# A normalising round moved from the end of a unit to its middle, in a mixture-of-experts kernel

**Trace summary.** One profiled execution on the slowest core, in us unless ns is written; L12 is line 12 of the kernel. 1 busy time (PEld: TensorE's weight loads), 2 busy tenths in 40 slices (PEclk: granted clock), 3 DMA queues, 4 the chain that ended last, 5 costly groups with the idle time before them and its releaser, 6 DMA issues.

```text
span 1936.6 us, 30597 instructions
## 1 busy us (share of the span) xinstructions
PE 1905.5 (98%) x10836; PEld 1794.8 (93%) x10836; DVE 1213.0 (63%) x2111; ACT 809.0 (42%) x1500; POOL 1297.1 (67%) x975
## 2 busy tenths in 40 slices
PE   8999999999999999999999999999999999999997
PEld 7888888888888889889899999999999999999996
DVE  4656556554465433455577777677677777776775
ACT  5644444444434444444433333334433343343332
POOL 2766566565677777778757667778766776676673
PEclk9999999999999999999999999999999999999999
DMA  9422122123667777777787777777777777777773
GB/s 255 118 75 66 55 71 70 56 66 124 235 230 251 254 250 250 254 246 251 261 289 240 221 232 235 239 224 229 226 236 245 230 241 215 235 236 236 225 238 102
DMA packets 306902, 388.01 MB, mean 200 GB/s; under 512 B 21152, under 2 KB 209728, under 8 KB 306752
## 3 DMA queue, kind: packets, MB, share of 16 engines
q1 hardware_dynamic: 306032, 386.03, 62.8%
q10 hardware_dynamic: 720, 0.03, 0.0%
HBM read 288.91 MB, written 97.07 MB: 199 GB/s over the span
## 4 chain that ended last, share of the span: by engine, by line
PE 95%; DVE 2%; DMA 1%; ACT 1%; issue 0%; SPq 0%; ACTq 0%; DVEq 0%
PE ps L1692 15%; PE ps L1694 15%; PE ps L1695 15%; PE ps L1758 8%; PE ps L1724 8%; PE ps L1760 8%; PE ps L1759 8%; PE ps L1723 8%; PE ps L1722 8%; PE ps L1586 1%; PE ps L1569 1%; DMA w2f<-w2c 0%; PE ps L1600 0%; PE ps L1789 0%; PE ps L1554 0%
## 5 line engine op out<-in xcount | busy, mean ns | idle before, releaser
L1692 PE MATMUL ps<-ring_parts,w1h 128*128 128x384 f32 x1552 | 521.4, 336 | 3.2 <-DVE hh L1213 2.8
L1695 PE MATMUL ps<-ring_parts,w1l 128*128 128x384 f32 x1552 | 519.0, 334 | 0.0
L1388 DVE TENSOR_TENSOR eacc<-ps,eacc 128x384 f32<-128x384 f32 x500 | 311.7, 648 | 224.6 <-PE ps L1760 224.5
L710 POOL TENSOR_TENSOR w1l<-raw,w1h 128x768 fp32r<-128x768 f32 x120 | 226.0, 1884 | 156.7 <-PE ps L1695 155.9
L1694 PE MATMUL ps<-x_parts,w1h 128*128 128x384 f32 x960 | 321.7, 335 | 0.0
L1692 PEld LDWEIGHTS ps<-ring_parts,w1h 128*128 128x128 f32 x1552 | 291.5, 188 | 19.6 <-issue 5.5
L1758 PE MATMUL ps<-gparts,w2f 128*128 128x384 f32 x896 | 304.4, 340 | 3.5 <-DVE eacc L1388 2.1
L1760 PE MATMUL ps<-gparts,w2f 128*128 128x384 f32 x896 | 299.8, 335 | 0.0
L1759 PE MATMUL ps<-gparts,w2f 128*128 128x384 f32 x896 | 299.7, 334 | 0.0
L1695 PEld LDWEIGHTS ps<-ring_parts,w1l 128*128 128x128 f32 x1552 | 291.3, 188 | 0.0
L1724 PE MATMUL ps<-w2p,hh 128*128 128x512 f32 x672 | 266.7, 397 | 0.0
(11 more groups left out here) (165 smaller groups left out, 3560.1 us busy)
## 6 DMA issues: line engine op xcount, KB each, us to landing
w2f<-w2c SPq DMA_DIRECT2D x448, 256.0 KB, 4.6
raw<-in_moe_w SPq DMA_DIRECT2D x192, 256.0 KB, 3.9
w1h<-w1c SPq DMA_DIRECT2D x64, 512.0 KB, 5.8
w1l<-w1c SPq DMA_DIRECT2D x64, 512.0 KB, 7.5
w2c<-w2p SPq DMA_DIRECT2D x96, 256.0 KB, 5.3
w1c<-w1h SPq DMA_DIRECT2D x32, 512.0 KB, 5.3
w1c<-w1l SPq DMA_DIRECT2D x32, 512.0 KB, 6.2
w2c<-t2h SPq DMA_DIRECT2D x32, 512.0 KB, 2.9
```

The source lines that it names most:

```text
L710: nc.gpsimd.tensor_tensor(w1l[:, u % 2, B22:T1, :].rearrange("p m c -> p (m c)"), r[:, KW:4 * KW], w1h[:, u % 2, B22:T1, :].rearrange("p m ...
L1388: nc.vector.tensor_tensor(dst, src, dst, ALU.add).then_inc(e_taken, 1)
L1692: nc.tensor.matmul(bank, wh, xh, start=(i in (M1, M5) or i == M2 and u <= FIRST_S) and kt == 0, stop=False, skip_group_check=True)
L1695: last = nc.tensor.matmul(bank, wl, xh, start=False, stop=kt == KH - 1, skip_group_check=True)
```

**Timings so far.**

| what | us |
|---|---|
| median of 3 runs | 1938.73 |
| lowest, highest | 1937.62, 1942.96 |
| profiled execution, its own time | 1938.42 |
| span of the profiled execution | 1936.6 |
| TensorE (PE) busy | 1905.5 (98%) |
| VectorE (DVE) busy | 1213.0 (63%) |
| ScalarE (ACT) busy | 809.0 (42%) |
| GpSimd (POOL) busy | 1297.1 (67%) |

**Reference program.**

```python
x = moe_w_out_of(leaky(attention(q, k, v, g_norm) @ moe_w_in))     # 2304 tokens x 512
logits = x @ w_gate                                                # 2304 x 8
P = np.exp(logits - logits.max())
for _ in range(8):
    P /= P.sum(1, keepdims=True) + 1e-09                           # rows
    P /= P.sum(0, keepdims=True) + 1e-09                           # columns
    P *= N / E
for e in range(E):
    out += P[:, e:e+1] * (np.maximum(x @ w1[e], 0.0) @ w2[e])      # 512 -> 1024 -> 512
```

**Patch.** Even rounds (r = 0, 2, 4, 6) stand behind M7 (i = 4) instead of M4 (i = 6). The bank holds M5's sums at that time, so the matrix product of ones does not start the bank anew: ScalarE first copies zeros (the columns of `wg` that are zero) into the spare columns, and the product adds to them. M3 of the same unit waits until the sums are copied, instead of the next unit's M1. VectorE copies the sums and scales the gate ahead of C12's sum; and in units of the experts it takes the second-layer tile 4 ahead of C21's low part.

```diff
-        COLUMNS_AT = {(GATE_UNIT + 1 + (r + 1) // 2, 6 if r % 2 == 0 else 2): r for r in range(ROUNDS)}
+        COLUMNS_AT = {(GATE_UNIT + 1 + (r + 1) // 2, 4 if r % 2 == 0 else 2): r for r in range(ROUNDS)}
...
                 nc.scalar.activation(m5s[:, :], side_bank(u), ACT.Copy).then_inc(snap, 1)
+                if (u, 4) in COLUMNS_AT:
+                    nc.scalar.activation(spare(u)[:, 0:EXPERTS], wg[:, 0, EXPERTS:2 * EXPERTS], ACT.Copy)\
+                        .then_inc(spare_zero, 1)
                 take_x2(u, 3)
...
                     block_sum(u, 1, M7, chain_bank(u), m5s[:, :], 3, c22[:, :])
+                take_columns(u, 4)
+                gates(u, 4)
                 take_sum(u, 3)
...
                     else:
+                        take_sum(u, 4)
                         take_rest(u, C21)
-                take_sum(u, 4)
-                gates(u, 6)
+                if mlp(u):
+                    take_sum(u, 4)
...
-                    if (u - 1, 6) in COLUMNS_AT:
-                        pe.wait_ge(cols_taken, COLUMNS_AT[u - 1, 6] + 1)
                 elif i == M2:
...
                 elif i == M3:
                     pe.wait_ge(snap, 3 * u + 3)
+                    if (u, 4) in COLUMNS_AT:
+                        pe.wait_ge(cols_taken, COLUMNS_AT[u, 4] + 1)
...
-                pe.wait_ge(side_lo, 2 * u + (1 if i == 2 else 2))
+                if i == 4:
+                    pe.wait_ge(spare_zero, (r + 2) // 2)
+                else:
+                    pe.wait_ge(side_lo, 2 * u + (1 if i == 2 else 2))
...
-                    nc.tensor.matmul(spare(u)[:, 0:EXPERTS], ones[:, :], cpart[:, :], start=True, stop=True)\
+                    nc.tensor.matmul(spare(u)[:, 0:EXPERTS], ones[:, :], cpart[:, :], start=i == 2, stop=True,
+                                     skip_group_check=True)\
                         .then_inc(cols_done, 1)
```

More of the change, by code:

```diff
@@ L230, in moe_program @@
         max_part = sem("max_part")
+        spare_zero = sem("spare_zero")
         max_turned = sem("max_turned")
```

**Predicted.** TensorE was taken to bound the kernel. From 1938.7 us, 2.4 us of waits for C11's low part go and perhaps 0.4 us of new waits come: 1936.7 us, with a range of 1933.5 to 1940.5 us.

**Effect.** Run time went up by 0.87%.

The changed kernel takes 1956.12 us (median of 4 runs, 1954.31 to 1959.61) beside 1939.08 us for the kernel before: the ratio is 1.0087 with a 95% interval of 1.0065 to 1.0108, so it is slower by about 17 us. The profiled execution took 1959.61 us, its span is 1957.8 us, 21.2 us more than before.

The account below looks back on a forecast made before the run.

Parts of the forecast that it names:

- the wait of the column product for C11's low part: On TensorE, behind a round left over on VectorE: 2.4 us in three units, 1.2 at most in one, should go.
- eight column products and the copy of zeros: The column sums stay on TensorE, about 0.39 us each; the copy is small and on ScalarE, not the limit.
- The size of 0.39 us for a column product: Each round's column sum on TensorE was put at about 0.39 us, two in a unit at 0.8 us.
- the 2.0 us by which a unit with two rounds was longer: 17.6 us against an ordinary 15.64: put down to two column sums, 0.8 us, and TensorE's idle 1.22 us before the first.
- VectorE would need 5.8 us behind M7: Block sum 0.6, column copy 0.2, round 3.3 and C12 1.7 us just fit beside TensorE's work, perhaps 0.4 us new waits.
- about 6.0 before the next M1: Behind M7, TensorE has three second blocks and two products, 5 of 13 blocks of 15.64 us, before needing C12's low part.
- the 3.3 us of the round: Length taken for the moved round on VectorE ahead of C12's sum, within the 5.8 us behind M7.
- an exposed round: In four units the 3.3 us round lies wholly ahead of M1: adds 13, takes back 2.4, 1949 us; slower had 0.05.

**Why the prediction was wrong.**

The main cause: the round (VectorE's scaling of the gate) that was moved ahead of C12's sum met a row of GpSimd's long operations there. Three of its operations each lasted until the GpSimd operation that they met had ended, and the round grew from 3.3 to about 7 us. So M1, the first product of the next unit on TensorE, waited 3.4 us for C12's low part in each of four units (13.6 us), and TensorE's clock fell behind these waits (another 7.6 us). The five units with rounds, 27 to 31, took 102.8 us instead of 83.8. With GpSimd's operations of these units cut to 8 columns, and nothing else altered, the changed kernel took 0.9969 (0.9955 to 0.9982) of the time of the kernel before, instead of 1.0087 (1.0065 to 1.0108).

- That the wait of the column product for C11's low part, 2.4 us in three units, would go: right. The changed kernel has no such wait. With the round alone put back at the unit's end it came back, 2.6 us in all.
- That eight column products and the copy of zeros would cost nothing new: right. With the round alone put back, and the product, its zeros and M3's wait left behind M7, the kernel took 0.9990 (0.9976 to 1.0003) of the time before. The size of 0.39 us for a column product was its length in the trace; the next product starts 0.14 to 0.25 us behind its start. So two of them are nearer 0.4 than 0.8 us of the 2.0 us by which a unit with two rounds was longer. As these products stay, the forecast does not hang on it.
- That VectorE would need 5.8 us behind M7 (0.6 for a block sum, 0.2 for the column copy, 3.3 for the round, 1.7 for C12), where TensorE leaves about 6.0 before the next M1: this is the step that failed, and in one term, the 3.3 us of the round. It was measured at the unit's end, where only its first operation met a long one of GpSimd, and carried to a place where three of them do; there it measured 6.9 to 7.4 us. In the unit whose M7 ended at 564.35 us it took 7.4 us (565.11 to 572.50; its first and last operation stand below), which makes the sum 9.9 us. TensorE had work until 570.86 us, 6.5 us with the column product. The difference is 3.4 us, and the trace has a wait of 3.38 us there.

```profile
565.11 0.20 DVE L1293 RECIPROCAL cinv<-csum 128x8 f32<-128x8 f32 x1
...
572.08 0.42 DVE L1272 TENSOR_REDUCE cpart<-gate 128x8 f32<-128x144 f32 x1
```

- The row that gave it away was read and not followed. The round's first product, of gate and cinv, lasted 1.32 us at the unit's end, and over all rounds from 0.31 to 1.94 us, for one shape (the first line below: ns min/median/max). The 1.32 us ended at 542.60, just behind GpSimd's operation of 2.40 us that began at 540.05 (542.45); after it GpSimd had only operations of 0.8 us, so the rest of that round was nearly spared. Where the round went, GpSimd has four operations of 1.83 to 2.40 us in a row already in the trace of the kernel before (three of them below, where M7's block sum starts at 552.24). They begin when VectorE has made the low part of C22, in front of M7's block sum, and in the changed kernel they lie at this place in all four units.

```profile
L1290 DVE SCALAR_TENSOR_TENSOR gate<-gate,cinv x8: 307/816/1940, 524.1 to 582.5; 128x144 f32<-128x144 f32 x8
```

```profile
540.05 2.40 POOL L723 TENSOR_TENSOR w2p<-raw,w2p 128x1024 fp32r<-128x1024 f32 x1
...
553.50 1.83 POOL L710 TENSOR_TENSOR w1l<-raw,w1h 128x768 fp32r<-128x768 f32 x1
555.29 2.40 POOL L716 TENSOR_TENSOR w1l<-tt,w1h 128x1024 fp32r<-128x1024 f32 x1
557.65 2.40 POOL L723 TENSOR_TENSOR w2p<-raw,w2p 128x1024 fp32r<-128x1024 f32 x1
```

- That an exposed round would at most add 13 us: this was named as the strongest way to a slower kernel, at 1949 us, and a slower kernel had a chance of 0.05. The waits of 13.6 us come near its 13 us by coincidence: it took a round of 3.3 us that lies wholly ahead of M1, and what came was a round of about 7 us of which about half lies beside TensorE's work. It also left out the clock. Behind the 3.4 us of idle time TensorE ran at half its clock for some us; with zero-weight products put into the wait, the clock stayed at 1.00 and units 27 to 31 took 95.2 instead of 102.8 us, 11.4 us above the 83.8 before. That is the waits alone, and its ratio of 1.0058 (1.0042 to 1.0075) is near what the named 1949 us would have been, 1.0053.
- Tile 4's earlier copy had no term in the forecast. It gains about 1.4 us in unit 25, where TensorE had waited 1.2 us for that copy; with this part alone undone the wait was there again. It is too small to change the outcome.

The Trainium skill, page "SBUF — State Buffer", section "Who interferes with whom", states the rule behind this: VectorE and GpSimd share one pair of ports, taken as an exclusive lock for a whole instruction, by VectorE's operations with two inputs in SBUF (against a GpSimd operation that reads SBUF) and by those such as tensor_scalar that can, where their operands allow it, run over two ports, but on trn2 not by tensor_reduce. The traces agree operation by operation: the two products of the gate (two inputs in SBUF) went from 0.31 to as much as 1.9 and 2.1 us and the tensor_scalar of 18 elements from 0.18 to 1.9 us, while the reductions stayed at 0.30 us and the copy of the sums from PSUM at 0.16.

**What to carry to other kernels.**

The length of a piece of work belongs to its place: before moving VectorE work, lay GpSimd's timeline over the new place, and price each VectorE operation of the kinds that met it here (a product of two operands in SBUF, a tensor_scalar from SBUF to SBUF) at up to one GpSimd operation, however small it is. The reductions and reciprocals beside the same GpSimd operations kept their length. If one operation has two lengths in the trace (0.31 and 1.32 us here, for the product of gate and cinv), find out what it met before either is put into a sum. And price a wait that leaves TensorE idle for some us with the slower products behind it, not by its own length alone.

**What the runs showed of the hardware.**

The cost of meeting GpSimd went by the number of VectorE operations that met it, not by their size: with the tensor_scalar of 18 elements left out (0.2 us), each wait fell by 2.4 us, from 13.6 to 4.1 us in all four units, and the kernel went from 1.0087 to 0.9984 (0.9975 to 0.9994) of the time before. GpSimd's operations followed each other without a gap, and VectorE's next operation of this kind came too late each time to start ahead of GpSimd's next one: in one unit the tensor_scalar started 0.58 us and the product of gate and rinvs 0.41 us behind the start of the GpSimd operation that it met.

The clock showed two levels in these stretches: products of one shape followed each other every 0.17 us, or every 0.32 us at a granted clock of 0.50. Waits of 3.4 us brought the lower one on, waits of at most 1.5 us (with the tensor_scalar left out) did not bring it on: there it stayed at 1.00. The Trainium skill, page "TensorE: Matmul & The Clock Gate", section "What's actually happening", gives the same two levels, 1.2 and 2.4 GHz, set by how busy TensorE has been.
